# A dynamic-convolution MLP on one core: first tile's convolution summed by TensorE, w_out's bound from sums of absolute values, low rows of w_in loaded twice, and the first tiles' work on VectorE reordered

**Profile.** How to read it: one execution, slowest core, us unless ns; L and a number is a source line. 1 busy time by engine, 2 the same in 40 slices (tenths; PEclk the granted TensorE clock), 3 DMA queues, 4 the chain that set the end, 5 groups by cost and what they waited for, 6 DMA issues and landing times.

```text
span 1111.1 us, 21269 instructions
## 1 busy us (share of the span) xinstructions
PE 1066.3 (96%) x9112; PEld 736.9 (66%) x9112; DVE 788.0 (71%) x998; ACT 659.9 (59%) x1348; POOL 492.0 (44%) x392
## 2 busy tenths in 40 slices
PE   1769999999999999999999999999999999999998
PEld 0346776766767767667677676676766766767666
DVE  6877776768787677877767778676878767687711
ACT  2455665665655656666556575565666665656654
POOL 0434454444544434545444454444454543444433
PEclk9889999999999999999999999999999999999999
DMA  8020100102001020200202020010201102000000
GB/s 252 13 75 15 70 24 17 61 18 73 18 27 66 4 75 18 73 18 18 73 6 76 15 76 18 18 61 18 73 18 49 44 5 74 18 15 18 18 18 15
DMA packets 15638, 46.17 MB, mean 42 GB/s; under 512 B 1980, under 2 KB 8892, under 8 KB 13368
## 3 DMA queue, kind: packets, MB, share of 16 engines
q1 hardware_dynamic: 15420, 44.53, 11.7%
q10 hardware_dynamic: 124, 0.29, 0.2%
HBM read 29.34 MB, written 12.58 MB: 38 GB/s over the span
## 4 chain that ended last, share of the span: by engine, by line
PE 94%; DVE 3%; DMA 1%; ACT 1%; SPq 0%; issue 0%; POOL 0%; ACTq 0%; POOLq 0%
PE out_ps L666 31%; PE out_ps L672 15%; PE h_ps L633 10%; PE h_ps L634 10%; PE h_ps L635 10%; PE h_ps L636 10%; PE h_ps L643 6%; PE t_ps L614 2%; DMA rawX<-in_moe_w_in_dram 1%; DVE conv L463 1%; PE t_ps L617 1%; DVE prod L456 1%; DVE wo L487 0%; DVE w_abs L547 0%; DVE wlX L487 0%
## 5 line engine op out<-in xcount | busy, mean ns | idle before, releaser
L227 POOL TENSOR_TENSOR gl<-g,gh 128x512 f16<-128x512 f32 x384 | 490.0, 1304 | 610.6 <-ACT g L330 610.6
L328 ACT ACTIVATE gh<-h_ps 128x512 f16<-128x512 f32 x512 | 319.1, 623 | 232.3 <-PE h_ps L646 232.3
L666 PE MATMUL out_ps<-wo,gh 128*128 128x192 f16 x4096 | 359.8, 246 | 0.0
L666 PEld LDWEIGHTS out_ps<-wo,gh 128*128 128x128 f16 x4096 | 332.7, 98 | 40.7 <-issue 40.7
L330 ACT ACTIVATE g<-h_ps 128x512 f32<-128x512 f32 x512 | 323.5, 632 | 0.0
L502 DVE TENSOR_TENSOR gl<-g,gh 128x512 f16<-128x512 f32 x128 | 112.2, 877 | 250.8 <-ACT g L330 250.8
L463 DVE TENSOR_TENSOR conv<-conv,prod 128x768 f32<-128x768 f32 x192 | 227.1, 1183 | 1.1
L456 DVE TENSOR_TENSOR prod<-xbuf,taps 128x768 f32<-128x768 f32 x192 | 208.0, 1096 | 0.0
L633 PE MATMUL h_ps<-xT,whA 128*128 128x512 f16 x512 | 195.8, 382 | 10.8 <-DMA wlX<-wlX 10.8
L634 PE MATMUL h_ps<-xT,wlA 128*128 128x512 f16 x512 | 195.8, 382 | 0.0
L635 PE MATMUL h_ps<-xT,whX 128*128 128x512 f16 x512 | 195.7, 382 | 0.0
(11 more groups left out here) (55 smaller groups left out, 447.7 us busy)
## 6 DMA issues: line engine op xcount, KB each, us to landing
xbuf<-in_x_dram SPq DMA_DIRECT2D x15, 1344.0 KB, 5.7
out_dram<-stage SPq DMA_DIRECT2D x32, 384.0 KB, 2.3
taps<-in_weight_gen_dram SPq DMA_DIRECT2D x16, 224.0 KB, 5.9
xT_again<-xT SPq DMA_DIRECT2D x32, 64.0 KB, 1.9
rawO<-in_moe_w_out_dram SPq DMA_DIRECT2D x4, 384.0 KB, 12.7
rawA<-in_moe_w_in_dram SPq DMA_DIRECT2D x1, 1024.0 KB, 8.5
rawX<-in_moe_w_in_dram SPq DMA_DIRECT2D x2, 512.0 KB, 11.1
xbuf<-in_x_dram SPq DMA_DIRECT2D x2, 384.0 KB, 7.1
```

The source lines that it names most:

```text
L227: nc.gpsimd.tensor_tensor(gl[:, f % RING, :], g[:, f % RING, :], gh[:, f % RING, :], ALU.subtract).then_inc(s_gl_p, 1)
L328: nc.scalar.activation(gh[:, f % RING, :], h_ps[f % GROUP][:], ACT.Prelu, scale=SHRINK, alpha=SLOPE).then_inc(s_gh, 1)
L666: nc.tensor.matmul(out_of(j), gh[:, f % RING, j * P:(j + 1) * P], wo[:, f, part, :], start=f == 0 and j % 2 == 0 and part == 0, stop=False ...
```

**Timings so far.**

| | before |
|---|---|
| time, median of 3 runs | 1113.11 us (1112.89 to 1113.62) |
| the profiled execution's own time | 1112.92 us |
| its span | 1111.1 us |
| TensorE (PE) matmul busy | 1066.3 us, 96% |
| VectorE (DVE) busy | 788.0 us, 71% |
| ScalarE (ACT) busy | 659.9 us, 59% |
| GpSimd (POOL) busy | 492.0 us, 44% |
| mean granted TensorE clock | 0.992 |

**Computes.**

```python
def _attn_ref(x, weight_gen):            # x (4, 4096, 192), weight_gen (4, 4096, 8, 7), float32
    w = softmax(weight_gen) over its last axis, kernel_size 7
    x_pad = 6 rows of zeros ahead of each sequence of x
    out = np.einsum('bshk,bskhg->bshg', w, x_unf)     # 7 neighbouring rows, 24 columns a head
    return out.reshape(B, S, D)

def _moe_ref(x, w_in, w_out):            # x (16384, 192), w_in (192, 2048), w_out (2048, 192)
    h = x @ w_in
    g = np.maximum(0.01 * h, h)
    return (g @ w_out).astype(np.float32)
```

**Modification.**

- The first tile's seven products no longer go through VectorE's six additions: VectorE writes each to a buffer of its own (five in g, which is still unused, two in prod), and TensorE adds them up in two banks of h_ps with float32 matmuls against the identity. The scales and both parts of x of tile 0 are then made from PSUM.
- w_out's bound: ScalarE sums each row's absolute values (accum_out) in four pieces, and one copy by VectorE spreads the four sums; VectorE's folds and reduction of w_out are gone.
- w_in's last 64 rows are loaded into both halves of rawD, so the split gives all copies (whD, wlD) where they are wanted; whC and the DMA moves of weights are gone. w_in's bound folds the first half of the columns of rawA, then half-width rows of rawD, split between the two halves of the partitions.
- All eight halo loads are issued by SyncE (before: four by SyncE, four by ScalarE).
- VectorE's low part of x is written in two instructions a row, one of them at another place of the tile xs; the transposed blocks so hold the low rows where whA serves for them.
- VectorE's first tile has an order of its own, with low pieces of the weights between parts of tile 1's convolution. ScalarE splits seven pieces ahead of the first leaky-relu (before: five), and its order in tile 0 changes.
- TensorE's warm-up runs on a zeroed tile junk, 20 matmuls at the start, 8 before and 4 after the first transposes (before: 20 and 2, once the first piece of w_in was there).

```diff
...
-        HI_ORDER = [("A", 0), ("X", 0), ("A", 1), ("X", 1), ("O", 0), ("O", 1), ("A", 2), ("X", 2),
-                    ("O", 2), ("A", 3), ("X", 3), ("O", 3)]
-
-        HI_FIRST = 5
-        HI_IN = [3, 3, 1, 0]
-        LO_ORDER = [("A", 0), ("X", 0), ("O", 0), ("A", 1), ("X", 1), ("O", 1), ("A", 2), ("X", 2),
-                    ("O", 2), ("A", 3), ("X", 3), ("O", 3)]
-
-        LO_FIRST = 5
-        LO_IN = [3, 3, 1, 0]
+
+        HI_ORDER = [("A", 0), ("D", 0), ("A", 1), ("D", 1), ("O", 0), ("A", 2), ("D", 2), ("O", 1),
+                    ("A", 3), ("D", 3), ("O", 2), ("O", 3)]
+        HI_FIRST = 7
+        HI_IN = [3, 2, 0, 0]
+        LO_ORDER = [("A", 0), ("D", 0), ("A", 1), ("D", 1), ("O", 0), ("A", 2), ("D", 2), ("O", 1),
+                    ("A", 3), ("D", 3), ("O", 2), ("O", 3)]
...
+
+        g_rows = g[:].rearrange("p a b -> p (a b)")
+        prods0 = [g_rows[:, k * SUB * D:(k + 1) * SUB * D] for k in range(5)]
+        prods0 += [prod[:, k, :] for k in range(2)]
+
+        sums0 = h_ps[2:4]
+
+        def sum0_of(j):
+            return sums0[j // 2][:, j % 2 * D:(j % 2 + 1) * D]
+
...
-            for b in range(0, B, 2):
-                load_halo(sp, b)
+
+            for b in range(B):
+                for first, last in ((1, 17), (17, 32)):
+                    p0, p1 = b * PART_SEQ + first, b * PART_SEQ + last
+                    sp.dma_start(xbuf[p0:p1, 0, 0:HALO * D], x_rows[p0 - 1:p1 - 1, (T_PART - HALO) * D:]
+                                 ).then_inc(s_x0, DMA)
             sp.dma_start(rawA[:], w_in[0:P, :]).then_inc(s_rawA, DMA)
-
-            sp.dma_start(rawX[0:DR, :], w_in[P:D, :]).then_inc(s_rawX, DMA)
-            sp.dma_start(rawX[DR:P, :], w_in[0:DR, :]).then_inc(s_rawX, DMA)
+            for half in range(2):
+
+                sp.dma_start(rawD[half * DR:(half + 1) * DR, :], w_in[P:D, :]).then_inc(s_rawD, DMA)
             for n in range(N_PIECES):
                 sp.dma_start(rawO[:, n * PIECE_F:(n + 1) * PIECE_F, :],
                              w_out[n * PIECE:(n + 1) * PIECE, :].rearrange("(f p) d -> p f d", p=P)
...
+                if t == 0:
+                    act.wait_ge(s_scales0, 5)
+                else:
+                    act.wait_ge(s_conv, N_CONV * (t - 1) + SCALED)
                 for j in range(SUB):
-                    nc.scalar.activation(xs[:, j, 0:D], conv[:, j, :], ACT.Copy, scale=x_scale[:, j:j + 1]
-                                         ).then_inc(s_x_hi, 1)
+                    x_j = sum0_of(j) if t == 0 else conv[:, j, :]
+                    nc.scalar.activation(xs[:, j, 0:D], x_j, ACT.Copy, scale=x_scale[:, j:j + 1]).then_inc(s_x_hi, 1)
 
             def take_transposed(t):
                 act.wait_ge(s_transposed, 2 * t + 1)
                 nc.scalar.copy(xT[:, t % 2, 0:2, :], t_ps[:]).then_inc(s_xT_a, 1)
 
-            def leaky(n):
-
-                for f in range(n % NG * GROUP, (n % NG + 1) * GROUP):
+            def leaky(n, first=0, last=GROUP):
+
+                for f in range(n % NG * GROUP + first, n % NG * GROUP + last):
                     act.wait_ge(s_h, n // NG * NF + f + 1)
                     nc.scalar.activation(gh[:, f % RING, :], h_ps[f % GROUP][:], ACT.Prelu, scale=SHRINK, alpha=SLOPE
                                          ).then_inc(s_gh, 1)
...
                     hi_of_x(m + 1)
                 if m == 0:
                     for piece in HI_ORDER[HI_FIRST + sum(HI_IN[:i]):HI_FIRST + sum(HI_IN[:i + 1])]:
                         split_hi(piece)
                 if i == 2 and not last:
                     take_transposed(m + 1)
-                if n + 1 < NG * TILES:
+                if n == 1:
+
+                    leaky(2, 0, 2)
+                    hi_of_x(1)
+                    leaky(2, 2, GROUP)
+                elif n + 1 < NG * TILES:
                     leaky(n + 1)
...
-            for b in range(1, B, 2):
-                load_halo(act, b)
-            for half in range(2):
+            def abs_w_in(dst, raw):
+                nc.scalar.activation(dst, raw, ACT.Abs).then_inc(s_w_abs, 1)
+
+            def exp_half(half):
                 act.wait_ge(s_softmax0, N_SOFTMAX * half + 2)
                 nc.scalar.activation(half_taps(half), half_taps(half), ACT.Exp).then_inc(s_exp0, 1)
-                if half == 0:
-                    act.wait_ge(s_rawA, DMA)
-                    abs_of(w_abs[:, 0, :], rawA[:], s_w_abs)
-                    act.wait_ge(s_rawX, 2 * DMA)
-                    abs_of(w_abs[:, 1, :], rawX[:], s_w_abs)
-                    for piece in HI_ORDER[:2]:
-                        split_hi(piece)
-                    for n in range(2):
-                        abs_wo(n)
-                    hi_of_x(0)
-                    for n in range(2, N_PIECES):
-                        abs_wo(n)
-                    take_transposed(0)
+
+            exp_half(0)
+            act.wait_ge(s_rawA, DMA)
+            abs_w_in(w_abs[:, 0, :], rawA[:])
+            act.wait_ge(s_rawD, 2 * DMA)
+
+            abs_w_in(w_abs[0:DR, 1, 0:FF // 2], rawD[0:DR, 0:FF // 2])
+            abs_w_in(w_abs[DR:P, 1, 0:FF // 2], rawD[DR:P, FF // 2:FF])
+            exp_half(1)
+            hi_of_x(0)
+            for piece in HI_ORDER[:2]:
+                split_hi(piece)
+            for n in range(2):
+                abs_wo(n)
+            take_transposed(0)
+            for n in range(2, N_PIECES):
+                abs_wo(n)
             for piece in HI_ORDER[2:HI_FIRST]:
                 split_hi(piece)
             leaky(0)
...
                 for j in range(SUB):
-                    dve.wait_ge(s_x_hi, SUB * t + j + 1)
-                    nc.vector.scalar_tensor_tensor(xs[:, j, D:2 * D], conv[:, j, :], x_scale[:, j:j + 1], xs[:, j, 0:D],
-                                                   ALU.mult, ALU.subtract).then_inc(s_x_lo, 1)
+                    x_j = sum0_of(j) if t == 0 else conv[:, j, :]
+
+                    dve.wait_ge(s_x_hi, j // 2 * 2 + 2 if t == 0 else SUB * t + j + 1)
+                    nc.vector.scalar_tensor_tensor(xs[:, j, 2 * P:3 * P], x_j[:, 0:P], x_scale[:, j:j + 1],
+                                                   xs[:, j, 0:P], ALU.mult, ALU.subtract).then_inc(s_x_lo, 1)
+                    nc.vector.scalar_tensor_tensor(xs[:, j, D:2 * P], x_j[:, P:D], x_scale[:, j:j + 1],
+                                                   xs[:, j, P:D], ALU.mult, ALU.subtract).then_inc(s_x_lo, 1)
...
+            def w_in_top():
+
+
+                dve.wait_ge(s_w_abs, 1)
+                nc.vector.tensor_tensor(w_abs[:, 0, 0:1024], w_abs[:, 0, 0:1024], w_abs[:, 0, 1024:2048], ALU.max
+                                        ).then_inc(s_w_top, 1)
+                dve.wait_ge(s_w_abs, 3)
+                dve.wait_ge(s_w_top, 1)
+                nc.vector.tensor_tensor(w_abs[:, 0, 0:1024], w_abs[:, 0, 0:1024], w_abs[:, 1, 0:1024], ALU.max
+                                        ).then_inc(s_w_top, 1)
+                for k, width in enumerate((512, 256)):
+                    dve.wait_ge(s_w_top, k + 2)
+                    nc.vector.tensor_tensor(w_abs[:, 0, 0:width], w_abs[:, 0, 0:width], w_abs[:, 0, width:2 * width],
+                                            ALU.max).then_inc(s_w_top, 1)
+                dve.wait_ge(s_w_top, 4)
+                nc.vector.tensor_reduce(w_top[:], w_abs[:, 0, 0:256], AX_X, ALU.max).then_inc(s_w_top, 1)
+                dve.wait_ge(s_w_top, 5)
+                nc.vector.tensor_copy(w_spread[:, 0, :], w_top[:].to_broadcast([P, P])).then_inc(s_w_spread, 1)
+
+            def w_out_top():
+                dve.wait_ge(s_wo_abs, N_PIECES)
+                nc.vector.tensor_copy(w_spread[:, 1, :].rearrange("p (n c) -> p n c", n=4),
+                                      wo_sum[:].unsqueeze(2).to_broadcast([P, 4, P // 4])).then_inc(s_w_spread, 1)
...
+            def product0(k):
+                rows = xbuf[:, 0, k * D:k * D + SUB * D].rearrange("p (r g) -> p r g", g=G)
+                w = taps[:, 0, :].rearrange("p (r k) -> p r k", k=K)[:, 0:SUB * H, k:k + 1]
+                nc.vector.tensor_tensor(prods0[k].rearrange("p (r g) -> p r g", g=G), rows,
+                                        w.to_broadcast([P, SUB * H, G]), ALU.mult).then_inc(s_prod0, 1)
+
+            def scales0():
+                dve.wait_ge(s_sum0, 2)
+                for half in range(2):
+                    nc.vector.tensor_reduce(x_top[:, 2 * half:2 * half + 2],
+                                            sums0[half][:, 0:2 * D].rearrange("p (j d) -> p j d", j=2), AX_X, ALU.max,
+                                            apply_absolute_value=True).then_inc(s_scales0, 1)
+                dve.wait_ge(s_scales0, 2)
+                exponent(x_top[:]).then_inc(s_scales0, 1)
+                dve.wait_ge(s_scales0, 3)
+                unscale_of(x_unscale[:], x_top[:]).then_inc(s_scales0, 1)
+                dve.wait_ge(s_scales0, 4)
```

(184 more changed lines are left out.)

3 lines of the change are left out of this document (removed).

**Forecast.** The prediction took VectorE, busy nearly throughout 10 to 65 us, to bound the start-up, the only part that could move; 5 + 6.5 + 2 = 13.5 us less gave 1099.5 us, range 1092 to 1107.

**Effect.** The kernel needs nearly the same time, 0.26% less.

The changed kernel takes 1110.37 us (median of 9 runs, 1108.68 to 1111.11), the kernel before 1112.98 us in the same comparison: ratio 0.9974, 95% interval 0.9964 to 0.9984, 2.6 us faster. The profiled execution took 1110.37 us, its span is 1108.6 us.

What follows compares the result with a forecast made beforehand.

Steps and rivals of the forecast that it cites:

- First hidden group 5 us earlier, near 29 us: Start-up: with additions and w_out folds off VectorE, the first hidden group starts near 29 us instead of 34.35.
- The 14 float32 sums: Tile 0's products added by TensorE: estimated 0.6 to 1.2 us per matmul, ending near 22 us.
- TensorE's waits behind it 8 us in place of 14.5: After the first hidden group: TensorE's remaining waits put at 8 us, 6.5 less, with duplicating transfers gone.
- about 16 us: Tile 1's convolution: work VectorE still owes before TensorE can transpose that tile, about 16 us.
- Low clock 2 us shorter: Start-up: TensorE's stretches at the low clock become 2 us shorter.
- From about 65 us to the end TensorE runs without a gap: After start-up: TensorE has no gap and unchanged weights and columns per tile, so only the start-up can move the time.
- The rival cause, VectorE's order: First tile, from the experiments: VectorE's two idle stretches set TensorE's 5.98 us wait; moving the softmax would give 1102 us.

**Why the prediction missed the size.**

**The direction was right, the size was off by a factor of five.** The prediction was 13.5 us faster (1099.5 us, range 1092 to 1107); measured were 2.6 us (1110.4 us), outside the range.

**The main cause is that VectorE and GpSimd get in each other's way in the first two tiles, 0 and 1.** There VectorE computes the convolution of the next tile while GpSimd writes the low parts of g. With GpSimd's low parts of these tiles cut to one column the changed kernel took 1093.85 us and the kernel before 1107.36: GpSimd's work there costs the one 16.5 us, the other 5.7, and the difference of 10.8 us is what is missing. In the traces VectorE's products and additions of 768 columns take 0.95 us alone and up to 1.91 us beside GpSimd. The Trainium skill, in "SBUF — State Buffer", section "SBUF: two separate sides", says that a VectorE instruction with two inputs in SBUF and a GpSimd instruction that reads SBUF take an exclusive lock on a port pair for a whole instruction, and that the other is fully blocked; the trace agrees, with 1.91 us in place of 0.95. In the kernel before it was mostly GpSimd that waited in tile 1's convolution (three of its instructions took 12.30 us, while nine of VectorE's ran at 0.94); in the changed kernel VectorE waited, and twelve instructions of that convolution took 18.0 us in place of 12.2. Why the turns fell differently is not settled by these runs.

**How it became the end of the start-up.** VectorE works off its list in order, and tile 2's convolution stands ahead of its low part for tile 1's first hidden group. These rows are that low part, before and after:

```profile
95.69 0.69 DVE L502 TENSOR_TENSOR gl<-g,gh 128x512 f16<-128x512 f32 x1
```

```profile
93.91 0.68 DVE L515 TENSOR_TENSOR gl<-g,gh 128x512 f16<-128x512 f32 x1
```

It was ready at 96.4 us before and at 94.6 us after, only 1.8 us earlier. TensorE's need of it, after three quarters of that group's low-part matmuls, moved from about 99.7 to 88.7 us, 11.0 us earlier. The 3.3 us of slack that the kernel before had were used up, and a wait of 5.98 us came in their place. Behind it the clock was low. These are stretches of the changed kernel from 89 us: length, then busy us (and count) of TensorE, its weight loads, VectorE, ScalarE and GpSimd, the granted clock, DMA share and GB/s.

```profile
89.00:94.60 5.60, 0.00 (x0) 0.00 (x0) 5.57 (x6) 0.00 (x0) 2.32 (x2) 0.83 0.00 0
94.60:99.40 4.80, 4.75 (x14) 2.11 (x15) 4.63 (x15) 1.49 (x4) 0.00 (x0) 0.50 0.02 3
99.40:110.00 10.60, 10.60 (x88) 6.67 (x87) 4.00 (x5) 4.03 (x8) 3.39 (x3) 1.00 0.00 0
```

After the idle stretch TensorE runs 4.8 us at half of full speed (1.2 GHz), with hidden matmuls 0.43 us apart where they are 0.22 at the full 2.4 GHz; that is another 2.4 us.

**The terms one by one.**
- First hidden group 5 us earlier, near 29 us: right in kind and 2.0 us too low; it is 7.0 us earlier (27.32 for 34.35). The 14 float32 sums took 0.67 us each and ended at 18.0 us, not 22. With the additions put back on VectorE the group started at 29.98 us and the kernel took 1112.97 us.
- TensorE's waits behind it 8 us in place of 14.5: this is the step that failed. They are 16.2 us. 4.20 come before the second hidden group, where ScalarE idles 2.84 us for w_out's scale and then splits three pieces ahead of the first leaky-relu; 2.35 for a low part; 3.72 in the fourth group behind ScalarE's wait for tile 1's scales; and 5.98 in tile 1. The "about 16 us" that VectorE was said to owe for tile 1's convolution fit instructions of 0.94 to 1.03 us; the 13 products and additions alone took 19.0 us. And no wait beyond that convolution was named, where the longest one came.
- Low clock 2 us shorter: missed. Busy time times the missing share of the clock gives 1.7 + 1.7 + 2.3 = 5.7 us before (at 34, 45 and 65 us) and 2.4 + 2.9 + 2.4 = 7.7 after (at 36, 63 and 95 us), 2 us more.
- Together 7.0 - 1.7 - 2.0 = 3.3 us, against 2.5 between the spans.
- "From about 65 us to the end TensorE runs without a gap": true of the kernel before, and used as if it held for the changed one. Up to tile 1's transposes the sum was nearly right (11.6 us ahead); it stopped there, and 9.1 us were given back in the next 42 us.

**The 13.5 us come back with other terms.** With GpSimd's low parts of the first two tiles cut in both kernels the change is worth 1107.36 - 1093.85 = 13.5 us, just the number predicted. That is in part luck: the first hidden group starts 7.1 us earlier there (27.57 for 34.63) in place of 5, the waits behind it are 4.6 us in place of 10.8, where 8 and 14.5 were said, and little is left for the clock.

**The rival cause, VectorE's order, is real and smaller.** VectorE idles 2.98 us for tile 1's transposes and 3.43 us for ScalarE's exponential. With chunk 1's softmax moved into those stretches the kernel took 1107.59 us, 2.8 us less, and TensorE still waited 3.68 us in tile 1. With GpSimd's low parts cut the idle stretches stayed (1.99 and 3.60 us), and the wait was 0.40 us.

**That TensorE was held by GpSimd itself is not borne out.** None of its waits in the changed kernel is for a low part of GpSimd's. With the low parts cut to one column, GpSimd's first six were even done later than in the changed kernel, at 50.7 us in place of 48.9, and the kernel was 16.5 us faster.

**What stays open.** With ScalarE's first leaky group ahead of three weight splits the kernel took 1108.72 us, 1.7 us less, though VectorE idled 3.28 us for the first piece of w_out in place of 0.75: its 24 convolution instructions took 28.2 us in place of 34.1. Each edit to the order also redistributes the overlap, so a change of 1 or 2 us can't be put down to the edited wait alone. The low clock also differs from one execution to the next: five of the nine of the changed kernel, the profiled one among them, have a mean granted clock of 0.988 or 0.989 and took 1110.4 to 1111.1 us, the other four have 0.992 and took 1108.7 to 1109.5. What decides between them is not shown.

**What to carry to other kernels.**

When the bottleneck engine is made to start earlier, carry the helpers' positions forward too: for each helper, compare when its next results are ready with when they will now be needed, and take the slack of the old trace as the most that can be won before the helper sets the pace. Size VectorE's instructions of two SBUF inputs by their duration beside GpSimd, not by the lone one, wherever the new schedule lets both work. What an overlap costs a change can be measured by cutting the other engine's instructions short in both kernels: the difference of the two differences is its share.

**What was not expected of the hardware.**

Under nearly the same list of work the two engines took turns in two ways: before, three GpSimd instructions of 512 columns took 12.30 us while VectorE ran at 0.94 us an instruction; after, they took 5.32 us and some of VectorE's instructions 1.9 us. GpSimd's rows, before and then after:

```profile
41.18 12.30 POOL L227 TENSOR_TENSOR gl<-g,gh 128x512 f16<-128x512 f32 x3 [38.37 <-ACT g L330]
```

```profile
36.11 5.32 POOL L231 TENSOR_TENSOR gl<-g,gh 128x512 f16<-128x512 f32 x3 [33.29 <-ACT g L332]
```

Shorter instructions did not help GpSimd to its turn. In the changed kernel with its low parts cut to one column, six of them took 14.10 us while VectorE worked off its list without a pause, its convolution at 0.95 us an instruction; in a quiet stretch one took 0.19 us:

```profile
36.60 14.10 POOL L238 TENSOR_TENSOR gl<-g,gh 128x1 f16<-128x1 f32 x6 [31.00 <-ACT g L339]
52.46 0.19 POOL L238 TENSOR_TENSOR gl<-g,gh 128x1 f16<-128x1 f32 x1 [1.76 <-ACT g L339]
```
